# The high part of the activation from a second issue of the two-operand instruction, instead of a cast, in a fused attention and feed-forward kernel

## The diff under test

In each item VectorE writes g_hi first, by the instruction that makes g, with an output of type fp32r, and then issues that instruction again to write g in fp32. The cast from g to g_hi is gone. The wait for g_hi's buffer (`g_used`, signalled by TensorE) moves ahead of both instructions.

```diff
--- before.py
+++ after.py
@@ -594,16 +594,17 @@
 
             def split_g(n, f):
 
+                dve.wait_ge(ghi_done, n + 1)
                 dve.wait_ge(g_done, n + 1)
-                after_all(dve, g_used, n - 1)
-                nc.vector.tensor_copy(g_hi[:, f % 2, :], g).then_inc(ghi_done, 1)
-                dve.wait_ge(ghi_done, n + 1)
                 nc.vector.tensor_tensor(g_lo[:, f % 2, :], g, g_hi[:, f % 2, :].bitcast(F32),
                                         ALU.subtract).then_inc(glo_done, 1)
 
             def softplus(n, f):
 
                 dve.wait_ge(activated, n + 1)
+                after_all(dve, g_used, n - 1)
+                nc.vector.scalar_tensor_tensor(out=g_hi[:, f % 2, :], in0=h_bank[f % 2][:, 0:T], scalar=0.0,
+                                               in1=fold[:, f % 2, :], op0=ALU.max, op1=ALU.add).then_inc(ghi_done, 1)
                 after_all(dve, glo_done, n)
                 nc.vector.scalar_tensor_tensor(out=g, in0=h_bank[f % 2][:, 0:T], scalar=0.0,
                                                in1=fold[:, f % 2, :], op0=ALU.max, op1=ALU.add).then_inc(g_done, 1)
@@ -612,6 +613,9 @@
             def elu(n, f):
 
                 dve.wait_ge(activated, n + 1)
+                after_all(dve, g_used, n - 1)
+                nc.vector.scalar_tensor_tensor(out=g_hi[:, f % 2, :], in0=fold[:, f % 2, :], scalar=-1.0,
+                                               in1=h_bank[f % 2][:, 0:T], op0=ALU.add, op1=ALU.max).then_inc(ghi_done, 1)
                 after_all(dve, glo_done, n)
                 nc.vector.scalar_tensor_tensor(out=g, in0=fold[:, f % 2, :], scalar=-1.0,
                                                in1=h_bank[f % 2][:, 0:T], op0=ALU.add, op1=ALU.max).then_inc(g_done, 1)
```

## The program it belongs to

```python
q_s = softmax(q, axis=-1)
k_s = softmax(k, axis=2)
kv = np.einsum('bhsd,bhse->bhde', k_s, v)
x = np.einsum('bhsd,bhde->bhse', q_s, kv)      # then heads side by side: 2304 x 512
h = x @ moe_w_in
g = np.maximum(h, 0.0) + np.log1p(np.exp(-np.abs(h)))
x = g @ moe_w_out
h = x @ moe2_w_in
g = np.where(h > 0.0, h, np.exp(np.minimum(h, 0.0)) - 1.0)
out = g @ moe2_w_out
```

## Where the time went without the edit

| what | value |
|---|---|
| time, median of 3 (lowest, highest) | 890.2 us (889.4, 890.42) |
| span of the profiled execution | 887.2 us |
| busy in it: TensorE, VectorE, ScalarE, GpSimd | 861.4, 452.2, 361.6, 127.6 us |
| TensorE busy, 20 to 150 us, 150 to 320 us, 480 to 880 us | 119.55 of 130, 169.87 of 170, 400.00 of 400 us |
| VectorE busy, 20 to 150 us, 480 to 880 us | 111.73 of 130, 159.92 of 400 us |
| cast of g_hi (L599), 35 to 110 us: shortest, median, longest of 13 | 0.359, 3.554, 5.971 us |
| the same from 135 us on: shortest, median, longest of 174 | 0.359, 0.360, 2.464 us |
| two-operand instruction that makes g (L608, L616), mean of 96 each | 0.556, 0.554 us |
| subtract that makes g_lo (L601): shortest, median, longest of 192 | 0.557, 0.559, 2.798 us |

### Its profile

One profiled execution on the slowest core, in us unless ns is written; L12 is line 12 of the kernel. 1 busy time (PEld: TensorE's weight loads), 2 busy tenths in 40 slices (PEclk: granted clock), 3 DMA queues, 4 the chain that ended last, 5 costly groups with the idle time before them and its releaser, 6 DMA issues.

```text
span 887.2 us, 13336 instructions
## 1 busy us (share of the span) xinstructions
PE 861.4 (97%) x4912; PEld 809.6 (91%) x4912; DVE 452.2 (51%) x834; ACT 361.6 (41%) x681; POOL 127.6 (14%) x74
## 2 busy tenths in 40 slices
PE   4799999999999999999999999999999999999998
PEld 3689899999999999999999999999999999999997
DVE  7899976567555334334354534334334334334332
ACT  3866564545545334334565323223223223223222
POOL 4655411111110000000464300000000000000000
PEclk9999999999999999999999999999999999999999
DMA  9734411122102000000232001000000000000000
GB/s 208 184 88 135 114 41 41 41 65 55 40 13 72 1 1 1 0 0 0 72 120 94 24 1 37 1 1 32 4 0 25 10 0 24 12 0 21 15 0 35
DMA packets 60739, 36.12 MB, mean 41 GB/s; under 512 B 38944, under 2 KB 58400, under 8 KB 60704
## 3 DMA queue, kind: packets, MB, share of 16 engines
q1 hardware_dynamic: 59520, 35.36, 14.6%
q10 hardware_dynamic: 1184, 0.30, 0.2%
HBM read 30.93 MB, written 4.72 MB: 40 GB/s over the span
## 4 chain that ended last, share of the span: by engine, by line
PE 91%; DVE 6%; issue 2%; ACT 1%; DMA 1%; ACTq 0%; DVEq 0%
PE h L743 29%; PE y L778 15%; PE y L762 14%; PE h L748 14%; PE y L782 7%; PE y L766 7%; DVE g_hi L599 3%; PE u L730 2%; PE u L723 1%; DMA ubuf<-in_q_dram 1%; PE u L707 1%; DVE k_max L523 1%; DVE ubuf L556 0%; PE u L701 0%; DVE hidden_act L608 0%
## 5 line engine op out<-in xcount | busy, mean ns | idle before, releaser
L743 PE MATMUL h<-x_hi,w_hi 128*128 128x384 f32 x768 | 259.3, 338 | 0.8 <-DVE hidden_act L608 0.4
L743 PE MATMUL h<-x_hi,w_lo 128*128 128x384 f32 x768 | 259.1, 337 | 0.0
L748 PE MATMUL h<-x_lo,w_hi 128*128 128x384 f32 x768 | 164.2, 335 | 0.0
L409 ACT ACTIVATE hidden_act<-h 128x384 f32<-128x384 f32 x96 | 47.2, 492 | 280.4 <-PE h L748 280.3
L616 DVE SCALAR_TENSOR_TENSOR hidden_act<-hidden_act,h 128x384 f32<-128x384 f32 x96 | 53.2, 554 | 192.9 <-ACT hidden_act L411 192.7
L743 PEld LDWEIGHTS h<-x_hi,w_hi 128*128 128x128 f32 x768 | 144.6, 188 | 5.4 <-ACT x_hi L378 0.7
L743 PEld LDWEIGHTS h<-x_hi,w_lo 128*128 128x128 f32 x768 | 144.4, 188 | 3.8
L748 PEld LDWEIGHTS h<-x_lo,w_hi 128*128 128x128 f32 x768 | 135.9, 188 | 0.1
L762 PE MATMUL y<-g_hi,w_hi 128*128 128x384 f32 x384 | 135.2, 352 | 0.0
L599 DVE CAST g_hi<-hidden_act 128x384 fp32r<-128x384 f32 x192 | 103.5, 539 | 54.4 <-PE y L782 43.1
L762 PE MATMUL y<-g_hi,w_lo 128*128 128x384 f32 x384 | 129.4, 337 | 0.0
(11 more groups left out here) (91 smaller groups left out, 776.6 us busy)
## 6 DMA issues: line engine op xcount, KB each, us to landing
out_dram<-ubuf SPq DMA_DIRECT2D x18, 256.0 KB, 2.1
xy<-in_moe_w_in_dram SPq DMA_DIRECT2D x8, 512.0 KB, 4.2
xy<-in_moe_w_out_dram SPq DMA_DIRECT2D x8, 512.0 KB, 3.8
ubuf<-in_moe_w_in_dram SPq DMA_DIRECT2D x8, 512.0 KB, 3.3
ubuf<-in_moe_w_out_dram SPq DMA_DIRECT2D x8, 512.0 KB, 3.7
ubuf<-in_k_dram SPq DMA_DIRECT2D x14, 288.0 KB, 3.8
ubuf<-in_v_dram SPq DMA_DIRECT2D x28, 144.0 KB, 3.6
ubuf<-in_q_dram SPq DMA_DIRECT2D x26, 144.0 KB, 3.4
```

The costliest lines, as they stand in the source:

```text
L409: nc.scalar.activation(a, h_bank[f % 2][:, 0:T], ACT.Relu, scale=-1.0).then_inc(folded, 1)
L743: nc.tensor.matmul(h_bank[f % 2][:, 0:T], w[:, kk, cols], x_hi[:, kk, :], start=(kk == 0 and w is w1_hi), stop=False)
L748: last = nc.tensor.matmul(h_bank[f % 2][:, 0:T], w1_hi[:, kk, cols], x_lo[:, kk, :], start=False, stop=(kk == KB - 1))
```

## On the chip

About level: a run takes 0.16% less time than it did.

| | kernel before | changed kernel |
|---|---|---|
| median of 20 runs (lowest, highest) | 890.1 us (889.08, 890.42) | 888.8 us (887.58, 889.14) |
| ratio to before, 95% interval | | 0.9984 (0.9977 to 0.9991) |
| span of the profiled execution | 887.2 us | 887.0 us |

The changed kernel is 0.16% faster: 1.3 us by the medians, and by the interval 0.8 to 2.0 us. The two profiled spans differ by 0.2 us only: in the profile of the changed kernel the first item's low-part matmuls start 1.34 us later than in the one before, which is taken up at the end. So the profiles are compared stretch by stretch, not by their spans.

What follows compares the result with a forecast made beforehand. From 150 us on TensorE was taken as the bound, idling only in the first tile (10.5 us between 20 and 150 us). The sum was 890.2 - 0.4 + 0.5 = 890.3 us; likeliest no change, 890.2 us, range 886.5 to 892.4.

Steps and rivals of the forecast that it cites:

- The net gain of the first tile: In the first tile, six blocked items gain 1.8 us at most and some seven unblocked ones cost 1.4: about 0.4 us gained.
- the loss at the ends of tiles: At ten tile ends, x_lo comes some 0.7 us later, near when TensorE wants it: 0 to 0.2 us each, 0.5 in sum.
- the faster outcome: In the first tile, g_lo mostly slips in ahead of GpSimd and TensorE's 10.5 us idle halves: down to 884 us; faster 0.27.
- That the wait moves to g_lo and doesn't go away: In the first tile, g_lo would stand until GpSimd ends near 67.3 us; VectorE comes free about 0.3 us earlier, not 5.
- The gain of a blocked item: First-tile item held up by GpSimd: VectorE comes free about 0.3 us earlier; six such items give 1.8 us at most.
- The cost of an unhindered item: First-tile item not held up by GpSimd: a 0.56 us instruction replaces a 0.36 us cast, costing 0.2 us; some seven items.

## Review

### Why the forecast of no change was wrong

The forecast was no change, 890.2 us, as the sum of 0.4 us gained in the first tile and 0.5 us lost at the ends of tiles. The kernel became 1.3 us faster, 888.8 us (ratio 0.9984, interval 0.9977 to 0.9991), inside the range and on the faster side. Two steps of the sum failed. The net gain of the first tile, put at 0.4 us, was 1.5 us; and the loss at the ends of tiles, put at 0.5 us, was none. Together these are 1.6 us, against 1.5 us between the sum (890.3 us) and the measured time. The account of the first tile, that the wait for GpSimd moves and stays, was right in kind and wrong in size; the wait at the ends of tiles doesn't exist. Nor did the faster outcome come in the way that the forecast had for one, g_lo slipping in ahead of GpSimd: in the changed kernel g_lo stood for 3.29 to 5.63 us in all seven items that meet GpSimd's subtracts.

**The main cause.** In the first tile GpSimd splits weights and VectorE is the engine that TensorE waits for. With GpSimd's twelve subtracts replaced by zeros the kernel before takes 883.0 us in place of 889.8. In every second item there, VectorE's work stands until GpSimd ends. With the cast, the cast stood, and its end and g_lo were still to do afterwards: the next instruction began 0.72 us behind GpSimd. With the second issue, as changed, both two-operand instructions are done before, only g_lo stands, and the next instruction begins after 0.33 us. Six such items give 2.34 us and six unhindered ones, 0.14 us longer each, take 0.84 us back: 1.50 us net, and from the first to the fourth unit of attention (one comes every four items) VectorE's work measured 1.47 us shorter. What TensorE waits for there (three waits, of 4.7 us in all before the change) stands behind g_lo in VectorE's order. The parts were shown one by one. The change in the even items of the first tile alone took 887.95 us, 2.0 us less than before; in the odd ones alone 891.16 us, 1.2 us more; in the whole first tile alone 888.76 us, all of the gain.

**That the wait moves to g_lo and doesn't go away: right.** The forecast said that g_lo would stand in place of the cast and that VectorE would not come free 5 us earlier. g_lo took 5.63 us where the cast had taken 5.18. What told it was a single row, one g_lo of 2.80 us beside a GpSimd subtract of 2.39 us, hundreds of microseconds later in the same trace. The Trainium skill, page "SBUF — State Buffer", section "Who interferes with whom", states it as a rule: a VectorE instruction with two SBUF inputs contends with a GpSimd instruction that reads SBUF. The trace agrees: g_lo took 2.80 and 5.63 us beside GpSimd's subtracts and 0.56 us without. The two-operand instruction, one input in PSUM, kept its 0.55 us beside GpSimd (at 61.71 and 62.18 us, with GpSimd busy from 61.87 us on). The rows that the forecast named don't show this, since the two-operand instruction there ended before the GpSimd row began; another GpSimd instruction, from 61.13 to 62.60 us in the same trace, does.

**The gain of a blocked item, 0.3 us: too small.** It was 0.39 us. What counts is how much work stands behind the release, and that could be read from before: 68.03 - 67.31 = 0.72 us with a cast end and g_lo, against one g_lo.

**The cost of an unhindered item, 0.2 us: too large, and the count wrong.** The forecast took the difference of durations, 0.56 - 0.36. But the second two-operand instruction starts 0.47 us behind the first, not 0.56, so the item grew by 0.14 us only. And seven unhindered items were set against six blocked ones; in the stretch that matters there are six of each. Together these three steps turn 1.50 us (6 x 0.39 - 6 x 0.14) into 0.4 us (6 x 0.3 - 7 x 0.2).

**The loss at tile ends, 0 to 0.2 us at each of ten: none.** x_lo did come 0.74 us closer to TensorE's use of it, as forecast (0.7 us), but it still came in time: 6.23 us from item to item across the first tile end of the second layer, before and after. The change in the first tile alone took 888.76 us against 888.8 us for all tiles. From 480 to 880 us TensorE was busy for 400.00 of 400 us in both kernels. The forecast had the last part of x_lo ready near 548.8 us and wanted near 548.8 us, a margin of zero, and still put 0.5 us of loss on it. Its own rows give 546.03 + 1.96 + 0.7 = 548.7 us and, for the last of TensorE's four low-part matmuls, some 548.9 us (an estimate: they start 0.17 us apart from 548.35 on). In the changed kernel x_lo was ready at 546.43 + 1.96 = 548.39 us and that matmul started near 548.55, so some 0.16 us were left.

**Rivals that fell.** That TensorE gains by an earlier g_hi: no wait of TensorE for g_hi is listed between 46 and 110 us in either kernel, and with the change in the odd items alone, where it brings g_hi forward as well, the kernel is slower than before. What a longer VectorE costs there was shown by itself: with g written twice in the odd items the kernel took 892.7 us, 3.9 us over the changed one, 0.59 us more in each of six items (3.5 us). That the second issue saves time of itself: with zeros in GpSimd's place a unit of four items takes 19.7 us in either form.

**What stays open.** The medians with zeros, 883.0 us with the cast and 881.9 us with the second issue, are 1.1 us apart, where equality was expected. Most of it may be how the executions began (last section). The two profiles were 1.16 of their 1.6 us apart at the first item. And the five times of each form fall in two groups: with the cast one at 882.0 and four from 883.0 to 883.7 us, with the second issue three from 881.8 to 881.9 and two at 882.9 and 883.4 us. Group against group, the two forms are within 0.2 us. With five runs of each this is argued and not shown.

### What to carry to other kernels

Where two engines hold each other up, as here, moving work from behind the release to ahead of it gains time even if the work itself is longer, and the same edit costs time where nothing is held up: apply it only to the items that are blocked (here 887.95 us against 888.8 us for all). Count such an edit by the distance from the release to the next instruction and by start-to-start distances, not by durations of single instructions. And look along the whole trace for one case in which the instruction that would be next in line is held up as well: it tells whether a wait goes away or only moves.

### What was not expected of the hardware

- A two-operand instruction directly behind another with the same inputs starts 0.47 us after it, though each lasts 0.55 us; with a wait for the first one's result in between it was 0.59 us.
- Writing zeros with GpSimd held a cast up (1.35 us in place of 0.36, ended 0.21 us behind the zeros) and didn't hold a subtract with two SBUF inputs up (0.56 us).
- The clock granted to TensorE just ahead of the first tile differs from one execution to the next, whatever the kernel. In the profile of the kernel before it was 1.00 (2.4 GHz) from 34 to 38 us, the four attention matmuls there took 1.21 us, and the first item's low-part matmuls started at 38.43 us. In that of the changed kernel it was 0.50 (1.2 GHz), the same four took 2.26 us, and the item came at 39.77 us. Of eight profiles three began at 38.4 and five at 39.6 to 39.95 us. TensorE had just gone through short bursts of attention matmuls with gaps between, during which the clock was 0.50 from 26 us on in the changed kernel's profile and 0.57 from 30 to 34 us in the one before. This hides most of the change's gain in the two profiled spans (887.2 and 887.0 us). The times fall into two groups about 1 us apart (the changed kernel 887.6 to 887.9 and 888.6 to 889.1 us, before less clearly). In the profiles the two go together, as the three that began early have a time or span in the faster part of their kernel's runs, and the five that began late in the slower. That this is the cause of the two groups is argued, not shown.
